# Second layer's first product by Strassen's identity on 256-column blocks, with prefixes of a PSUM sum copied

### Which function is being tuned?

```python
def _moe2_ref(x, w_in, w_out):       # x: 3072 x 384, w_in: 384 x 2048, w_out: 2048 x 384
    h = x @ w_in
    g = np.where(h > 0.0, h, np.exp(np.minimum(h, 0.0)) - 1.0)
    return g @ w_out

def reference(...):
    x = attention(r, k, v, w, u)     # tokens x 384
    x = _moe_ref(x, w_in1, w_out1)   # the same shape, g = h * tanh(softplus(h))
    return _moe2_ref(x, w_in2, w_out2)
```

### What was edited?

In the second layer, the contraction blocks 0 and 1, the two output tiles of a unit and the two halves of a group's columns form 2 by 2 blocks. Strassen's identity (in the form with shared sums) makes their product of 7 block products of 256 columns, where there were 8. The third contraction block stays as two products of 512 columns. Sums of weight blocks are made and split once (GpSimd, ScalarE), those of token blocks once for each group (GpSimd, ScalarE, VectorE). Several outputs share prefixes of one running PSUM sum: ScalarE copies the sum out at four points of a step, GpSimd adds two of the copies, and VectorE adds the copies to 768 PSUM columns at the step's end (`add_to_h`). The three tiles of the second product stand between the parts of the first. PSUM output is drained by tiles; second-layer weights come in at other steps. The first group's columns are put in another order.

```diff
-for _j in range(UNITS):
-    W2_STEPS.setdefault(ALL - UNITS + 1 + _j, []).append((IN, _j))
+for _j, _v in enumerate((1, 2, 3, 4, 6, 7, 9, 10)):
+    W2_STEPS.setdefault(ALL - UNITS + _v, []).append((IN, _j))
...
+FAST = GROUP // 2
+EXTRA = 3
+EARLY_UNITS = 6
...
+            def weight_forms(j, n):
+                raw, _, _ = w_views(j)
+                a11, a12, a21, a22 = raw[:, 0, 128:], raw[:, 1, 128:], raw[:, 0, 0:128], raw[:, 1, 0:128]
+                pool.wait_ge(w_in_sem[j % W_BUFS], 16 * (j // W_BUFS + 1))
+                if j > N_W1:
+                    pool.wait_ge(w2_done, j - N_W1)
+                pool.tensor_tensor(w_sums[:, 0, :], a21, a22, ALU.add).then_inc(w_form, 1)
+                pool.wait_ge(w_form, 3 * n + 1)
+                pool.tensor_tensor(a21, a11, a21, ALU.subtract).then_inc(w_form, 1)
+                pool.tensor_tensor(w_sums[:, 1, :], w_sums[:, 0, :], a11, ALU.subtract).then_inc(w_form, 1)
+                pool.wait_ge(w_form, 3 * n + 3)
+                pool.tensor_tensor(w_sums[:, 2, :], a12, w_sums[:, 1, :], ALU.subtract).then_inc(w_forms, 1)
+            def weight_lo(j):
                 raw, hi, lo = w_views(j)
+                kind, n = w_block(j)
                 pool.wait_ge(w_hi_done, j + 1)
-                pool.tensor_tensor(lo, raw, hi.bitcast(f32), ALU.subtract).then_inc(w2_done, 1)
+                m = pool.tensor_tensor(lo, raw, hi.bitcast(f32), ALU.subtract)
+                if kind == IN:
+                    more_hi, more_lo = w_more(n)
+                    m = pool.tensor_tensor(more_lo, w_sums, more_hi.bitcast(f32), ALU.subtract)
+                m.then_inc(w2_done, 1)
...
+            def x_forms_of(g):
+                b11, b12, b21, b22 = [x2_raw[:, t, half * FAST:(half + 1) * FAST] for t in range(2) for half in range(2)]
+                t1, t2, t4 = [x_sums[:, i * FAST:(i + 1) * FAST] for i in range(3)]
+                pool.wait_ge(x2_loaded, 16 * (2 * KT + g))
+                pool.wait_ge(w2_done, sum(len(W2_STEPS.get(V, [])) for V in range(ALL - UNITS + 5 + UNITS * g)))
+                pool.tensor_tensor(t1, b12, b11, ALU.subtract).then_inc(x_form, 1)
+                pool.wait_ge(x_form, 3 * g + 1)
+                pool.tensor_tensor(b12, b22, b12, ALU.subtract).then_inc(x_form, 1)
+                pool.tensor_tensor(t2, b22, t1, ALU.subtract).then_inc(x_form, 1)
+                pool.wait_ge(x_form, 3 * g + 3)
+                pool.tensor_tensor(t4, b21, t2, ALU.subtract).then_inc(x_forms, 1)
+            def add_prefixes(V):
+                pool.wait_ge(prefix_done, 4 * fast(V) + 3)
+                pool.tensor_tensor(prefix[:, 2, :], prefix[:, 2, :], prefix[:, 0, :], ALU.add).then_inc(both_done, 1)
...
+            def second_tile(W, o):
+                layer, unit, i = W // ALL, W % UNITS, W % 2
+                if o == 0:
+                    pe.wait_ge(g_split, W + 1)
+                    if W < UNITS or ALL <= W < ALL + UNITS:
+                        w_ready(pe, layer, OUT, unit)
+                    if W == 0:
+                        pe.wait_ge(h_free, 2)
+                        pe.wait_ge(x_done, PER)
+                        pe.wait_ge(state_done, PER)
+                    elif unit == 0 and W < ALL:
+                        pe.wait_ge(y_free, W // UNITS)
+                if unit == 0 and W >= ALL:
+                    pe.wait_ge(y_part, KT * fast(W) // UNITS + o + 1)
+                cols = slice(o * 128, (o + 1) * 128)
+                for t in range(2):
+                    f = 2 * unit + t
+                    terms = [(wout_hi[:, f, cols], g_hi[i][:, t, :]), (wout_hi[:, f, cols], g_lo[i][:, t, :]),
+                             (wout_lo[:, f, cols], g_hi[i][:, t, :])]
+                    for j, (a, b_) in enumerate(terms):
+                        m = nc.tensor.matmul(y_ps[:, o, :], a, b_, start=unit == 0 and t == 0 and j == 0,
+                                             stop=unit == UNITS - 1 and t == 1 and j == 2, skip_group_check=True)
+                if o == KT - 1:
+                    m.then_inc(y_unit, 1)
+                elif W >= ALL - 1 and unit == UNITS - 1:
+                    m.then_inc(y_tile, 1)
...
+            def fast_step(V):
+                unit, x, W = V % UNITS, V // UNITS % 2, V - LAG
+                f0, f1 = [slice((2 * unit + t) * 128, (2 * unit + t + 1) * 128) for t in range(2)]
+                ta, tb = slice(0, FAST), slice(FAST, GROUP)
+                bank, (more_hi, more_lo) = h_bank(V), w_more(unit)
+                def weights(kt, cols):
+                    return win_hi[:, kt, cols], win_lo[:, kt, cols]
+                def sum_weights(i):
+                    return more_hi[:, i, :], more_lo[:, i, :]
+                def tokens(kt, cols):
+                    return x_hi[x][:, kt, cols], x_lo[x][:, kt, cols]
+                def add(out, w_, t, start=False):
+                    for j, (a, b_) in enumerate(((w_[0], t[0]), (w_[0], t[1]), (w_[1], t[0]))):
+                        m = nc.tensor.matmul(out, a, b_, start=start and j == 0, stop=True, skip_group_check=True)
+                    return m
+                if unit == 0:
+                    pe.wait_ge(x2_done, fast(V) // UNITS + 1)
+                if V < ALL + UNITS:
+                    w_ready(pe, 1, IN, unit)
+                if V == ALL:
+                    pe.wait_ge(h_free, ALL)
+                elif V == ALL + 1:
+                    pe.wait_ge(x_done, N_ITEMS)
+                else:
+                    pe.wait_ge(g_done, V - 1)
+                add(bank[:, 0, ta], weights(0, f1), tokens(0, ta), start=True).then_inc(prefix_ps, 1)
+                add(bank[:, 1, ta], weights(1, f1), tokens(1, ta), start=True)
+                add(bank[:, 1, tb], sum_weights(2), tokens(1, tb))
+                add(bank[:, 1, :], weights(2, f1), tokens(2, slice(0, GROUP)))
+                second_tile(W, 0)
+                pe.wait_ge(prefix_done, 4 * fast(V) + 1)
+                add(bank[:, 0, ta], sum_weights(1), tokens(KT, tb))
+                add(bank[:, 0, tb], sum_weights(0), tokens(KT, ta)).then_inc(prefix_ps, 1)
+                second_tile(W, 1)
+                pe.wait_ge(prefix_done, 4 * fast(V) + 3)
+                add(bank[:, 0, ta], weights(0, f0), tokens(0, tb)).then_inc(prefix_ps, 1)
+                second_tile(W, 2)
+                pe.wait_ge(prefix_done, 4 * fast(V) + 4)
+                add(bank[:, 0, ta], weights(1, f0), (x_more[x][:, 0, :], x_more[x][:, 1, :]))
+                add(bank[:, 0, :], weights(2, f0), tokens(2, slice(0, GROUP))).then_inc(h_done, 1)
...
             for V in range(2 * ALL + LAG):
-                if 2 <= V < 2 * ALL:
+                if ALL <= V < 2 * ALL:
+                    fast_step(V)
+                    continue
+                if 2 <= V < ALL:
...
+            def keep_prefix(V, i):
+                bank = h_bank(V)[:, 0, :]
+                act.wait_ge(prefix_ps, 3 * fast(V) + (1, 2, 2, 3)[i])
+                if i == 0 and V > ALL:
+                    act.wait_ge(h_sum, fast(V))
+                if i == 3:
+                    act.wait_ge(both_done, fast(V) + 1)
+                cols = slice(FAST, GROUP) if i == 2 else slice(0, FAST)
+                act.activation(prefix[:, (1, 2, 0, 0)[i], :], bank[:, cols], ACT.Copy).then_inc(prefix_done, 1)
+            def exponential(V):
+                act.wait_ge(h_sum, fast(V) + 1)
+                act.wait_ge(g_split, V - 1)
+                act.activation(T[V % 2], h_bank(V)[:, 0:2, :], ACT.Exp).then_inc(e_done, 1)
...
+            def drain_tile(G, o):
+                if o < KT - 1:
+                    act.wait_ge(y_tile, (KT - 1) * (G - GROUPS + 1) + o + 1)
+                else:
+                    act.wait_ge(y_unit, UNITS * (G + 1))
+                if o == 0:
+                    if G == GROUPS - 1:
+                        act.wait_ge(x2_stored, 16 * (GROUPS - 1))
+                    elif G == GROUPS:
+                        act.wait_ge(x2_stored, 16 * GROUPS)
                     else:
-                        act.wait_ge(y_unit, ALL - UNITS + n + 1)
-                act.activation(hi, raw, ACT.Copy).then_inc(w_hi_done, 1)
+                        act.wait_ge(out_stored, 16 * (G - GROUPS))
+                act.activation(y_sb[:, o, :], y_ps[:, o, :], ACT.Copy).then_inc(y_part, 1)
...
+                    elif V == ALL - 1:
+                        keep_prefix(ALL, 0)
+                        arctan(V)
+                        keep_prefix(ALL, 1)
+                        keep_prefix(ALL, 2)
+                        sine(V)
+                        keep_prefix(ALL, 3)
+                        act.preload_act_table(ACT.Exp)
...
+                elif ALL < V < 2 * ALL:
+                    group_ends = (V - LAG) % UNITS == UNITS - 1
+                    keep_prefix(V, 0)
+                    exponential(V - 1)
+                    keep_prefix(V, 1)
+                    keep_prefix(V, 2)
+                    if group_ends:
```

(128 more changed lines are left out.)

47 lines of the change are left out of this document (31 added, 16 removed).

### What did one profiled run look like?

One profiled execution on the slowest core, in us unless ns is written; L12 is line 12 of the kernel. 1 busy time (PEld: TensorE's weight loads), 2 busy tenths in 40 slices (PEclk: granted clock), 3 DMA queues, 4 the chain that ended last, 5 costly groups with the idle time before them and its releaser, 6 DMA issues.

```text
span 860.0 us, 14255 instructions
## 1 busy us (share of the span) xinstructions
PE 854.4 (99%) x6249; PEld 708.1 (82%) x6249; DVE 498.4 (58%) x563; ACT 380.2 (44%) x402; POOL 171.0 (20%) x113
## 2 busy tenths in 40 slices
PE   9999999999999999999999999999999999999998
PEld 7888888888888888888888888888888888888886
DVE  8897766555666655653369454454454554554443
ACT  6787665576656557656697211121121121120211
POOL 3752344332334422200237200000000000000000
PEclk9999999999999999999999999999999999999999
DMA  8532441222232122202224110110110000100101
GB/s 311 206 118 109 154 148 58 63 90 63 65 105 97 55 63 90 65 1 82 92 74 131 54 37 1 38 37 0 37 37 1 37 1 1 37 0 1 37 1 37
DMA packets 20065, 56.62 MB, mean 66 GB/s; under 512 B 2976, under 2 KB 5280, under 8 KB 20000
## 3 DMA queue, kind: packets, MB, share of 16 engines
q1 hardware_dynamic: 14832, 44.87, 15.4%
q10 hardware_dynamic: 5168, 10.82, 3.6%
HBM read 44.28 MB, written 9.44 MB: 62 GB/s over the span
## 4 chain that ended last, share of the span: by engine, by line
PE 99%; ACT 0%; issue 0%; DVE 0%; POOL 0%; POOLq 0%
PE y_ps L870 46%; PE h_ps L813 34%; PE a_ps L813 11%; PE a_ps L670 2%; PE a_ps L647 1%; PE a_ps L660 1%; PE y_ps L677 1%; PE h_ps L635 1%; PE y_ps L813 1%; PE h_ps L690 0%; PE a_ps L702 0%; PE y_ps L702 0%; PE a_ps L718 0%; PE y_ps L718 0%; PE y_ps L723 0%; PE a_ps L723 0%
## 5 line engine op out<-in xcount | busy, mean ns | idle before, releaser
L813 PE MATMUL h_ps<-x_split,win_hi 128*128 128x512 f32 (+1 forms) x864 | 265.8, 389 | 0.1
L870 PE MATMUL y_ps<-g_hi,wout_hi 128*128 128x512 f32 x576 | 224.1, 389 | 0.0
L870 PE MATMUL y_ps<-g_lo,wout_hi 128*128 128x512 f32 x576 | 224.1, 389 | 0.0
L870 PE MATMUL y_ps<-g_hi,wout_lo 128*128 128x512 f32 x576 | 224.0, 389 | 0.0
L813 PEld LDWEIGHTS h_ps<-x_split,win_hi 128*128 128x128 f32 x864 | 159.8, 188 | 33.2 <-DVE x_split L1178 0.2
L813 PE MATMUL h_ps<-x_split,win_lo 128*128 128x512 f32 (+1 forms) x432 | 166.8, 386 | 0.0
L1235 DVE TENSOR_TENSOR g_lo<-mid,g_hi 128x1024 fp32r<-128x1024 f32 x96 | 145.9, 1520 | 3.3
L1242 DVE TENSOR_TENSOR mid<-mid 128x1024 f32<-128x1024 f32 x48 | 60.2, 1255 | 143.4 <-ACT mid L993 143.4
L870 PEld LDWEIGHTS y_ps<-g_hi,wout_lo 128*128 128x128 f32 x576 | 108.1, 188 | 22.5
L870 PEld LDWEIGHTS y_ps<-g_lo,wout_hi 128*128 128x128 f32 x576 | 108.1, 188 | 22.4
L870 PEld LDWEIGHTS y_ps<-g_hi,wout_hi 128*128 128x128 f32 x576 | 108.1, 188 | 22.4
(11 more groups left out here) (135 smaller groups left out, 808.6 us busy)
## 6 DMA issues: line engine op xcount, KB each, us to landing
att<-in_att SPq DMA_DIRECT2D x20, 584.0 KB, 4.8
att<-in_att SPq DMA_DIRECT2D x20, 512.0 KB, 3.7
w_raw<-in_w_in SPq DMA_DIRECT2D x16, 384.0 KB, 5.6
w_raw<-in_w_out SPq DMA_DIRECT2D x16, 384.0 KB, 3.1
x_dram<-mid ACTq DMA_DIRECT2D x6, 768.0 KB, 3.3
att<-x_dram SPq DMA_DIRECT2D x6, 768.0 KB, 4.4
out<-mid ACTq DMA_DIRECT2D x5, 768.0 KB, 3.8
mid<-in_first_T SPq DMA_DIRECT2D x2, 512.0 KB, 5.5
```

Of the source, the lines that this page charges most:

```text
L813: m = nc.tensor.matmul(ps, a, b_, start=n == 0, stop=n == len(terms) - 1)
L870: m = nc.tensor.matmul(y_ps[:, o, :], a, b_, start=unit == 0 and t == 0 and j == 0, stop=unit == UNITS - 1 and t == 1 and j == 2, skip_gro ...
```

### What were the times without the change?

| what | value |
|---|---|
| median of the runs | 862.48 us |
| profiled execution, its span | 860.0 us |
| TensorE busy, share of the span | 854.4 us, 99% |
| VectorE, ScalarE, GpSimd busy | 498.4, 380.2, 171.0 us |
| busy in 600 to 700 us: TensorE, VectorE, ScalarE, GpSimd | 100.00, 48.80, 18.72, 0.00 us |
| granted TensorE clock, mean | 1.000 |
| CAST of g to its high part in the second layer (L1233) | 700 ns each |
| ScalarE copy from h_ps to mid, 1024 columns (L1060), first layer | 1017 ns median |
| ScalarE copy of 8 PSUM columns (L947) | 170 ns median |
| GpSimd TENSOR_TENSOR of 128x1024 (L298) | 2626 ns mean |

### Did it help?

Change in run time: +1.3%.

The kernel with the change takes 874.04 us (median of 4 runs, 871.38 to 875.21), beside 862.58 us before: ratio of the means 1.0128, 95% interval 1.0108 to 1.0148. It is slower by 11.5 us where 6.5 us faster was forecast. The profiled execution of the changed kernel is the fastest of its four (871.38 us), so some 2 us of the 11.5 are not placed by any row here.

The account below looks back on a forecast made before the run. The prediction took TensorE to bound the kernel: 862.5 us, less 10.3 for cheaper matmuls, plus 2.2 at the end and 1.5 at the change of layers, gives 855.9; it predicted 856 us, range 852.5 to 860.5.

Parts of the forecast that it names:

- That the kernel is bound by TensorE, and what 256-column matmuls cost: Second layer: TensorE always busy; 256-column matmuls cost 0.119 us each, 512-column 0.227, so a step's first product takes 3.87 us.
- That a step gains 0.21 us, 10.3 us in all: Second layer's first product: 3.87 us for 4.08, saving 0.21 us a step, 10.3 us over 48 steps.
- That the waits are hidden in a steady step: Steady second-layer steps: ScalarE's copies ready with about 0.3 us to spare; VectorE's 6 to 7 us chain needed after 9.7.
- That 2.2 us are lost at the end: After the last first product, one 4.1 us second product must hide a 6.3 us chain: 2.2 us lost.
- That the change of layers costs about 1.5 us: At the change of layers, ScalarE's table functions stand between the copies: about 1.5 us lost.
- The strongest way to the other side: Every step: copies queued behind exponential or late add cost 0.3 us, 14 us in all, 870 us; slower by over 0.3%: 0.08.

### Why was the prediction wrong?

The main cause of the 11.5 us is the preparation of the second layer's weights around the change of layers, on GpSimd. Strassen's identity needs sums of weight blocks, and GpSimd makes them (four adds and subtractions of 0.46 us a block) and their low parts (1.0 to 2.0 us) beside the low parts of the blocks that it always made. Its busy time between 430 and 515 us rose from 28.6 to 57.5 us, ScalarE and it wait for each other in turn, and what TensorE waits for stands in the same two queues: in each step ScalarE copies a running PSUM sum four times, and GpSimd adds two of the copies (the prefix add). A step is one unit of 256 hidden features for one group of 512 tokens, and the second layer begins with step 48. From the start of step 45 to that of step 53 the kernel took 78.4 us for 65.3. With the weight sums left out it took 71.1 us there and 864.25 us in all, and with all of GpSimd's weight work left out, the low parts too that the kernel before had, 65.3 us and 858.33 us, at the same work on ScalarE. These 78.4, 71.1 and 65.3 us show it.

- **That the kernel is bound by TensorE, and what 256-column matmuls cost:** right. The forecast was 3.87 us for the first product of a step; its four parts take 1.75, 0.70, 0.35 and 1.06 us (means of 40 steps), 3.87 us before rounding.
- **That a step gains 0.21 us, 10.3 us in all:** mis-sized, since the second product was taken to cost what it did. It gained 0.156 us, from 8.16 to 8.00, 6.7 us over the 43 steps behind the change of layers. The second product costs more in between: its first tile, which follows 512-column matmuls, takes 1.365 us, the other two, which follow 256-column matmuls, 1.387 us each, 4.14 us for 4.08 in all. That did not change when the prefix add left GpSimd, so that engine is not the reason; what is stays open.
- **That the waits are hidden in a steady step:** right. The two copies were ready 0.3 us before TensorE's weights, as forecast, and in the middle of the layer TensorE never idles.
- **That 2.2 us are lost at the end, with only one second product to hide the last step's chain:** the mechanism was right and so was the idle time, 2.0 us in the trace. It was not foreseen that the clock then falls: TensorE had idled 2.0 us, and ran the last product in part at a pitch of 0.43 us instead of 0.23. From that product's start to the end of the span it is 9.0 us for 7.3. The end cost 3.9 us, of which 1.7 is the low clock.
- **That the change of layers costs about 1.5 us, by ScalarE's table functions between the copies:** this is the step that failed. It cost 13.1 us. The table functions account for an idle time of 0.3 us, in step 48. The forecast had put GpSimd's work there at nothing: neither the sums and low parts of 8 weight blocks, nor the sums of token blocks, nor the prefix add. Of the 13.1 us, 7.9 are idle time of TensorE and 4.3 are matmuls at the lower clock level after the two longer idle times.
- **The strongest way to the other side (copies late in every step, 870 us):** the result fell near that time, but not by that way. The copies were late in three steps only.

Order in GpSimd's queue is a part of it, but not the whole. With the first group's token sums made three steps earlier, where GpSimd idled, the kernel took 868.5 us with all its work, and TensorE's idle time before step 47 was gone. The rest did not yield to the one other order that was tried: with two prefix adds put ahead of weight work as well, the stretch stayed as long (73.8 us for 74.0) and the idle time moved from step 49 to step 50. The better place of the token sums takes 4.4 us off the 13.1, and 8.7 us of loss remain there. With the prefix add on VectorE instead, the rest as in the changed kernel, it took 876.79 us: VectorE made it late once in each later group of tokens, 3.3 us in all.

A part of the cost is VectorE and GpSimd slowing each other. In a steady step, GpSimd's add of 0.74 us takes 1.10, and the low part of g that VectorE starts meanwhile takes 1.65 us and not 1.23; it ends 1.23 + 0.42 us after its start, and 0.56 us of its span lie beside GpSimd's add. The Trainium skill, "SBUF — State Buffer", section "SBUF: two separate sides", says that GpSimd shares a port pair with VectorE's operations that have two SBUF inputs or run in a 2-port mode, and that whoever has it holds it for a whole operation. The trace agrees: with the prefix add on VectorE and the token sums made early, VectorE's add of 0.43 us took 1.90 us and ended 0.3 us after GpSimd's low parts of weights. In the steady steps this hides in idle time of VectorE; at the change of layers it lengthens a chain that is already late. How much of the 13.1 us is this sharing and how much the queues alone, no run separates: leaving out GpSimd's weight work takes away both.

The idle times also cost clock. TensorE's granted clock was 0.59 and 0.50 in 4 us stretches after idle times of 2.3 and 3.8 us; where the idle time before step 47 was taken away, it stayed at 1.00. The Trainium skill, "TensorE: Matmul & The Clock Gate", section "What's actually happening", has the two levels 1.2 and 2.4 GHz for an idle and a busy array, which the trace bears out: after the longer idle time 512-column matmuls ran 0.43 us apart at a granted clock of 0.50, for 0.227 us at 1.00. Whether the clock falls after a short idle time is not certain. Over the changed kernel and its six variants, it fell after both idle times of 3.8 us, and after 6 of the 13 between 2.0 and 2.6 us. At the very end TensorE idled 2.0 us in all seven: the changed kernel and two variants have a mean clock of 0.95 from 840 us on, the other four 0.99 or 1.00. So the idle time alone does not decide whether the end costs 1.7 us more; what does stays open.

### What carries over to other kernels?

A change that saves work on the busiest engine has to be priced on all the engines that prepare for it, at the stage where the preparation lies, not in the steady state: in the steady state GpSimd had 18% of its time in use (60.8 us of 330), at the change of layers 68%. When two in-order engines hand work to each other in turn and the main engine waits on both queues, sum the chain of hand-overs for one round before trusting that a copy of 0.4 us comes in time. An idle time of the matmul engine of 2 to 4 us can cost up to 2.5 us more in clock: after 3.8 us it did so both times, after 2.0 us in some executions (1.7 us) and in others not.

### What did the runs show of the hardware?

- Three matmuls of 256 columns cost 0.35 us in a row (0.118 us each, where one of 512 columns costs 0.227), so 256 columns cost 52% of 512; a switch from 256 to 512 columns was followed by six matmuls at 0.231 us instead of 0.227.
- VectorE and GpSimd hold each other up: the cast of g took 1.79 us for 0.69 and the low part of g 2.75 us for 1.23 while GpSimd made low parts of weights, with the prefix adds ahead of them in its queue:

```profile
473.33 1.79 DVE L1423 CAST g_hi<-mid 128x1024 fp32r<-128x1024 f32 x1
475.16 2.75 DVE L1425 TENSOR_TENSOR g_lo<-mid,g_hi 128x1024 fp32r<-128x1024 f32 x1
```

- ScalarE's PSUM copies of 256 columns take 0.38 us, two in a row 0.66.
